# Ten clamps on ScalarE, attention steps at other chunks, and the tail passes first in the last chunk

### What does this kernel compute?

```python
def reference(x, weight_gen, moe_w_in, moe_w_out, moe2_w_in, moe2_w_out):
    w = softmax(weight_gen, axis=-1)                         # 8 heads, 7 taps
    out = einsum('bshk,bskhg->bshg', w, rows_s_minus_6_to_s(x))   # zero padded
    t = out.reshape(B * S, 192)
    h = t @ moe_w_in                                         # 192 -> 2048
    g = where(h >= 1, h, where(h <= -1, 0, (h + 1) ** 2 / 4))
    t = g @ moe_w_out                                        # 2048 -> 192
    h = t @ moe2_w_in
    return (h - tanh(h)) @ moe2_w_out
```

### What does the change do?

In the first three Halves, ten of the 24 clamps (chunks 1, 3, 5, 7 of the first two, chunks 3 and 5 of the third) are computed by ScalarE as relu(1 - relu(0.5 - h/2)), as the kernel could already do for chunks named in `clamp_on_act`; that clamp now stands right behind the chunk's ReLU, ahead of the previous chunk's high part. The last four softmax steps of tile 1, which stood ahead of the first Half, stand in its first chunk. The softmax of tile 2 moves from the third Half to the second, its first two mixing steps from the fourth to the third, and the rest, the flip and the turn move two chunks forward; the softmax steps of tile 3 are spread over chunks 3 to 7 of the fifth Half. In the very last chunk the two passes into `sum_tail` come first, the tails are folded ahead of the transposes of the main part, the copy of the main sum is cut into two, and ScalarE and VectorE exchange the halves of the result that they copy.

```diff
@@ -159,7 +159,7 @@
         flat_main_ready = sem("flat_main_ready")
         flat_ready = sem("flat_ready")
         flat_stored = sem("flat_stored")
-        last_main_summed = sem("last_main_summed")
+        last_tail_summed = sem("last_tail_summed")
         last_main_ready = sem("last_main_ready")
         last_tail_ready = sem("last_tail_ready")
         result_ready = [sem(f"result_ready{half}") for half in range(2)]
@@ -246,21 +246,23 @@
         SPLITS_NEXT = ((0, 2), (0, 3), (1, 0), (1, 1))
         PRODUCTS = range(SOFTMAX_STEPS, SUM_STEPS)
         HALVES = [
-            Half(FIRST, Tile(0, 0), 0, 0, sums=SECOND, new_weights=True, attention=attend(TILE1, PRODUCTS, range(1, 8)),
+            Half(FIRST, Tile(0, 0), 0, 0, sums=SECOND, new_weights=True, clamp_on_act=(1, 3, 5, 7),
+                 attention=attend(TILE1, SOFTMAX[2:], (0, 0, 0, 0)) + attend(TILE1, PRODUCTS, range(1, 8)),
                  turn=TILE1, turn_products=tuple(zip((4, 5, 6, 7), PRODUCTS)),
                  splits=((0, 1, 2), (1, 1, 3), (3, 2, 0), (4, 2, 1), (5, 2, 2), (6, 2, 3), (7, 3, 0))),
-            Half(FIRST, Tile(0, 0), 1, HC, sums=SECOND, new_weights=True,
+            Half(FIRST, Tile(0, 0), 1, HC, sums=SECOND, new_weights=True, clamp_on_act=(1, 3, 5, 7),
                  turn=TILE1, turn_at=(3, 4), turn_products=tuple(zip((0, 1, 2), PRODUCTS[4:])),
+                 attention=attend(TILE2, SOFTMAX, (2, 3, 6, 6, 7, 7), exp=5),
                  splits=((0, 3, 1), (1, 3, 2), (2, 3, 3), (4, 4, 0), (5, 4, 1), (6, 4, 2), (7, 4, 3))),
-            Half(FIRST, TILE1, 0, 2 * HC, mid=Tile(0, 0), mid_sums=SECOND,
-                 attention=attend(TILE2, SOFTMAX, (0, 1, 3, 3, 4, 5), exp=2),
+            Half(FIRST, TILE1, 0, 2 * HC, mid=Tile(0, 0), mid_sums=SECOND, clamp_on_act=(3, 5),
+                 attention=attend(TILE2, MIXING[0:2], (6, 7)),
                  splits=((0, 5, 0), (1, 5, 1), (3, 5, 2), (7, 5, 3))),
             Half(SECOND, Tile(0, 0), 0, 3 * HC, new_weights=True,
-                 attention=attend(TILE2, MIXING[0:8], range(8)),
+                 attention=attend(TILE2, MIXING[2:10], range(8)),
                  splits=tuple((q, 6 + q // PARTS, q % PARTS) for q in range(2 * PARTS))),
-            Half(FIRST, TILE1, 1, 4 * HC, flip=TILE2, flip_at=4,
-                 attention=attend(TILE2, MIXING[8:], (0, 1, 2, 3, 4)) + attend(TILE3, SOFTMAX, (5, 5, 7, 7, 7, 7), exp=6)),
-            Half(SECOND, Tile(0, 0), 1, 5 * HC, new_weights=True, mid=TILE1, turn=TILE2, turn_at=(4, 5),
+            Half(FIRST, TILE1, 1, 4 * HC, flip=TILE2, flip_at=2,
+                 attention=attend(TILE2, MIXING[10:], (0, 1, 2)) + attend(TILE3, SOFTMAX, (3, 4, 6, 6, 7, 7), exp=5)),
+            Half(SECOND, Tile(0, 0), 1, 5 * HC, new_weights=True, mid=TILE1, turn=TILE2, turn_at=(2, 3),
                  attention=attend(TILE3, MIXING[:2], (0, 1))),
         ]
         for c in range(1, TILES - 1):
@@ -458,18 +460,22 @@
 
                 hi, lo = act_hi[q % 4], act_lo[q % 4]
                 pe.wait_ge(act_hi_ready, n + 1)
+                if n == 2 * CH * TILES - 1:
+
+                    nc.tensor.matmul(tail[:, :], down_tail[m][:, c, :], hi[:, :], start=False, stop=False)
+                    pe.wait_ge(act_lo_ready, n + 1)
+                    nc.tensor.matmul(tail[:, :], down_tail[m][:, c, :], lo[:, :], start=False,
+                                     stop=True).then_inc(last_tail_summed, 1)
+                    nc.tensor.matmul(main[:, :], down_hi[m][:, c, :], hi[:, :], start=False, stop=False)
+                    nc.tensor.matmul(main[:, :], down_lo[m][:, c, :], hi[:, :], start=False, stop=False)
+                    nc.tensor.matmul(main[:, :], down_hi[m][:, c, :], lo[:, :], start=False,
+                                     stop=True).then_inc(down_done, 1)
+                    return
                 nc.tensor.matmul(main[:, :], down_hi[m][:, c, :], hi[:, :], start=first, stop=False)
                 nc.tensor.matmul(main[:, :], down_lo[m][:, c, :], hi[:, :], start=False, stop=False)
-                if n == 2 * CH * TILES - 1:
-
-                    pe.wait_ge(act_lo_ready, n + 1)
-                    nc.tensor.matmul(main[:, :], down_hi[m][:, c, :], lo[:, :], start=False,
-                                     stop=True).then_inc(last_main_summed, 1)
-                    nc.tensor.matmul(tail[:, :], down_tail[m][:, c, :], hi[:, :], start=False, stop=False)
-                else:
-                    nc.tensor.matmul(tail[:, :], down_tail[m][:, c, :], hi[:, :], start=first, stop=False)
-                    pe.wait_ge(act_lo_ready, n + 1)
-                    nc.tensor.matmul(main[:, :], down_hi[m][:, c, :], lo[:, :], start=False, stop=final)
+                nc.tensor.matmul(tail[:, :], down_tail[m][:, c, :], hi[:, :], start=first, stop=False)
+                pe.wait_ge(act_lo_ready, n + 1)
+                nc.tensor.matmul(main[:, :], down_hi[m][:, c, :], lo[:, :], start=False, stop=final)
                 nc.tensor.matmul(tail[:, :], down_tail[m][:, c, :], lo[:, :], start=False,
                                  stop=final).then_inc(down_done, 1)
 
@@ -488,18 +494,22 @@
                 if step < SUM_STEPS - 1:
                     last.then_inc(product_turned, 1)
 
+            def fold_tails():
+
+                pe.wait_ge(fold_ready, 1)
+                pe.wait_ge(last_tail_ready, 1)
+                for j in range(J):
+                    bank, jj = hidden[j // (J // 2)], j % (J // 2)
+                    nc.tensor.matmul(bank[:, jj * D + P:(jj + 1) * D], tail_area[:, j * P:(j + 1) * P],
+                                     fold[:, :], start=True, stop=True)
+
             def turn_output(half):
 
-                bank = hidden[half]
+                pe.wait_ge(last_main_ready, half + 1)
                 for jj in range(J // 2):
                     j = half * (J // 2) + jj
-                    nc.tensor.transpose(bank[:, jj * D:jj * D + P], end_main[:, j * P:(j + 1) * P], identity[:, :])
-                if half == 0:
-                    pe.wait_ge(last_tail_ready, 1)
-                for jj in range(J // 2):
-                    j = half * (J // 2) + jj
-                    last = nc.tensor.matmul(bank[:, jj * D + P:(jj + 1) * D], tail_area[:, j * P:(j + 1) * P],
-                                            fold[:, :], start=True, stop=True)
+                    last = nc.tensor.transpose(hidden[half][:, jj * D:jj * D + P], end_main[:, j * P:(j + 1) * P],
+                                               identity[:, :])
                 last.then_inc(output_turned, 1)
 
             def run(ph, before):
@@ -529,8 +539,7 @@
                 before = ph
             for q in range(HC - LAG, HC):
                 down(before, q)
-            pe.wait_ge(fold_ready, 1)
-            pe.wait_ge(last_main_ready, 1)
+            fold_tails()
             for half in range(2):
                 turn_output(half)
 
@@ -588,11 +597,14 @@
             def end_last():
 
                 n = J // 2
-                act.wait_ge(last_main_summed, 1)
-                nc.scalar.activation(end_main[:, :], sum_main[FIRST][:, :], ACT.Copy).then_inc(last_main_ready, 1)
-                act.wait_ge(output_turned, 1)
-                nc.scalar.activation(result[:, 0:n, :].rearrange("p j d -> p (j d)"), hidden[0][:, 0:n * D],
-                                     ACT.Copy).then_inc(result_ready[0], 1)
+                act.wait_ge(down_done, 2 * CH * TILES)
+                for half in range(2):
+                    cols = slice(half * n * P, (half + 1) * n * P)
+                    nc.scalar.activation(end_main[:, cols], sum_main[FIRST][:, cols],
+                                         ACT.Copy).then_inc(last_main_ready, 1)
+                act.wait_ge(output_turned, 2)
+                nc.scalar.activation(result[:, n:J, :].rearrange("p j d -> p (j d)"), hidden[1][:, 0:n * D],
+                                     ACT.Copy).then_inc(result_ready[1], 1)
                 act.wait_ge(result_ready[1], 1)
                 store_last(act, 1)
 
@@ -615,15 +627,15 @@
                         nc.scalar.activation(c[:, :], h[:, :], ACT.Relu, bias=0.5, scale=half).then_inc(curve_ready, 1)
                     else:
                         nc.scalar.activation(c[:, :], h[:, :], ACT.Tanh).then_inc(curve_ready, 1)
+                    if q in ph.clamp_on_act:
+
+                        act.wait_ge(curve_ready, n + 1)
+                        nc.scalar.activation(c[:, :], c[:, :], ACT.Relu, bias=1.0, scale=-1.0).then_inc(clamp_ready, 1)
                     if ph.kind == FIRST and q > 0:
                         hi(ph, q - 1)
                     if q == 0 and before is not None and before.kind == FIRST:
                         hi(before, HC - 1)
                     if ph.kind == FIRST:
-                        if q in ph.clamp_on_act:
-
-                            act.wait_ge(curve_ready, n + 1)
```

(11 more changed lines are left out.)

### Where does the old version spend its time?

The page is one execution under the profiler, slowest core; times in us unless marked ns, Lnnn a source line. Parts: engine busy times, 40 slices in busy tenths (PEclk is TensorE's granted clock), DMA queues, the critical chain, the costliest instruction groups (busy, mean ns, idle before and its releaser), DMA issues.

```text
span 1209.0 us, 15887 instructions
## 1 busy us (share of the span) xinstructions
PE 1188.1 (98%) x5266; PEld 978.5 (81%) x5266; DVE 1039.4 (86%) x1713; ACT 793.3 (66%) x1426; POOL 42.9 (4%) x43
## 2 busy tenths in 40 slices
PE   8989899999999999999999999999999999999998
PEld 6868688888888888878888888888888888888877
DVE  8999798898988989799898988979899898977765
ACT  5876566666666666666666666666666666667754
POOL 4432000000000000000000000000000000000000
PEclk9989999999999999999999999999999999999999
DMA  8320102011020101102011020110101010000001
GB/s 231 98 61 5 46 14 50 5 19 41 14 51 10 22 32 17 47 15 50 1 19 44 14 51 7 18 40 14 50 13 30 22 19 9 14 14 6 9 1 27
DMA packets 112422, 37.74 MB, mean 31 GB/s; under 512 B 101338, under 2 KB 107990, under 8 KB 112340
## 3 DMA queue, kind: packets, MB, share of 16 engines
q1 hardware_dynamic: 112196, 36.54, 12.8%
q10 hardware_dynamic: 144, 0.20, 0.0%
HBM read 24.89 MB, written 6.29 MB: 26 GB/s over the span
## 4 chain that ended last, share of the span: by engine, by line
PE 44%; DVE 38%; ACT 10%; issue 5%; SPq 2%; DMA 1%; ACTq 0%; DVEq 0%
PE hidden L442 21%; DVE act_lo L790 10%; DVE act_full L802 7%; DVE act_full L819 5%; PE sum_main L472 4%; PE sum_tail L473 4%; ACT act_hi L604 4%; PE sum_main L462 4%; PE sum_main L461 4%; PE sum_tail L470 4%; DVE mixed L724 3%; DVE product L719 3%; DVE curve L799 3%; SPq L353 2%; ACT curve L628 2%
## 5 line engine op out<-in xcount | busy, mean ns | idle before, releaser
L604 ACT ACTIVATE act_hi<-act_full 128x512 fp32r<-128x512 f32 x512 | 323.2, 632 | 347.0 <-DVE act_full L802 244.3
L790 DVE TENSOR_TENSOR act_lo<-act_full,act_hi 128x512 fp32r<-128x512 f32 x512 | 349.5, 687 | 116.5 <-ACT act_hi L604 113.0
L442 PE MATMUL hidden<-in_hi,up_hi 128*128 128x512 f32 x512 | 201.1, 393 | 7.6 <-DVE in_tail L759 6.1
L442 PE MATMUL hidden<-in_tail,up_tail_hi 128*128 128x512 f32 x512 | 200.0, 391 | 3.4 <-DVE in_tail L744 3.4
L472 PE MATMUL sum_main<-act_lo,down_hi 128*128 128x512 f32 x511 | 200.3, 392 | 2.4 <-DVE act_lo L790 1.8
L442 PE MATMUL hidden<-in_lo,up_hi 128*128 128x512 f32 x512 | 199.8, 390 | 1.5 <-DVE in_lo L741 1.5
L462 PE MATMUL sum_main<-act_hi,down_lo 128*128 128x512 f32 x512 | 199.7, 390 | 0.0
L442 PE MATMUL hidden<-in_tail,up_tail_lo 128*128 128x512 f32 x512 | 199.7, 390 | 0.0
L461 PE MATMUL sum_main<-act_hi,down_hi 128*128 128x512 f32 x512 | 199.7, 390 | 0.0
L442 PE MATMUL hidden<-in_hi,up_lo 128*128 128x512 f32 x512 | 199.6, 390 | 0.0
L473 PE MATMUL sum_tail<-act_lo,down_tail 128*128 128x512 f32 x512 | 199.5, 390 | 0.0
(11 more groups left out here) (93 smaller groups left out, 1068.3 us busy)
## 6 DMA issues: line engine op xcount, KB each, us to landing
x_win<-in_x SPq DMA_DIRECT2D x14, 960.0 KB
out<-raw_up SPq DMA_DIRECT2D x360, 16.0 KB, 1.5
in_lo<-result SPq DMA_DIRECT2D x224, 16.0 KB, 1.8
raw_down<-in_moe_w_out SPq DMA_DIRECT2D x8, 384.0 KB, 4.6
raw_up<-in_moe_w_in SPq DMA_DIRECT2D x8, 256.0 KB, 3.5
raw_up_tail<-in_moe_w_in SPq DMA_DIRECT2D x16, 128.0 KB, 4.2
logits<-in_weight_gen SPq DMA_DIRECT2D x16, 112.0 KB, 2.3
end_main<-result SPq DMA_DIRECT2D x112, 16.0 KB, 1.8
```

Source lines behind the costliest of these rows:

```text
L442: last = nc.tensor.matmul(bank[:, :], w[m][:, c * P:(c + 1) * P], v[m][b][:, :], start=k == 0, stop=k == 4)
L604: nc.scalar.activation(act_hi[q % 4][:, :], act_full[q % 2][:, :], ACT.Copy).then_inc(act_hi_ready, 1)
L790: nc.vector.tensor_tensor(act_lo[q % 4][:, :], act_full[q % 2][:, :], act_hi[q % 4][:, :].bitcast(FP32), ALU.subtract).then_inc(act_lo_rea ...
```

### How long did it take before?

| | before |
|---|---|
| median of 3 runs | 1211.44 us (1210.7 to 1211.54) |
| profiled execution, its own time | 1210.8 us |
| its span | 1209.0 us |
| PE busy | 1188.1 us (98%) |
| DVE busy | 1039.4 us (86%) |
| ACT busy | 793.3 us (66%) |
| POOL busy | 42.9 us (4%) |
| mean granted TensorE clock | 0.996 of full speed |

### Faster or slower?

The edit hardly moved the run time (-0.3%).

The changed kernel takes 1208.01 us (median of 10 runs, 1207.01 to 1209.19) against 1211.37 us for the kernel before on the same chips; the ratio is 0.997, 95% interval 0.9961 to 0.9978. That is 3.4 us or 0.3% faster: the way that was forecast, but a third of the forecast 9.7 us and above the stated range.

The account below looks back on a forecast made before the run. TensorE, busy for 98% of the span, was taken as the bound, so only its gaps could be won; -4.5 - 5 - 0.7 + 0.5 = -9.7 us gave 1201.7 us, range 1197.0 to 1207.0 us.

Parts of the forecast that it names:

- first gap: Tile 0's second network waits 5.2 us for input VectorE delivers late; worth 7.2 us, 4.5 us expected back.
- second gap: Wait of 2.8 us on the tail of tile 2's input; flip and turn two chunks earlier win 5 of 6.3 us.
- the end: After the last matmul: the tail copy leaves the path and the last store is issued about 0.7 us earlier.
- the first chunk: Start of the kernel: a later first chunk, set at 0.5 us against the gain.
- The step: First three Halves: ten clamps leave VectorE, an estimated 7 us less work; ScalarE nearly full; 4.5 us expected back.
- the danger that ScalarE would fall behind: Rival, first three Halves: TensorE waits as before, second gap returns; 1212.5 us with one more us of stall; slower 0.03.
- The added mixing step: VectorE, ahead of `mid` at the first gap: costs about 1 us against the clamps' 7 us of work removed.

### Why was the prediction right in its direction and wrong in its size?

The forecast was 1201.7 us, by four terms: 4.5 us back at a first gap, 5 us at a second, 0.7 us at the end, 0.5 us lost in the first chunk. The kernel took 1208.01 us.

**The second gap: right, and the whole of the gain.** The forecast said that tile 2's input came too late because its flip and turn (the steps on VectorE and ScalarE that make the mixed tile the first network's input) stood where the second network's input is made, and that two chunks earlier they would be clear of it. Two chunks earlier, the waits of 2.8 us on its tail and 1.5 us on its low part disappear, with the slow clock behind them, and TensorE gains 6.5 us there; 5 had been forecast. With flip, turn and the attention steps around them put back two chunks later and all else left changed, the kernel takes 1211.43 us, ratio 0.9997 to the kernel before (0.9987 to 1.0006). This is the main cause of the measured outcome. That it was the meeting with the other input's work, and not lateness alone, was not tried apart.

**The first gap: wrong, and the largest miss.** The step said that ten clamps less on VectorE would let it deliver the second network's input 4.5 us earlier, at the price of a nearly full ScalarE. Instead TensorE waited for 6.5 us instead of 5.2 us, and with the slow matmuls behind it lost 2.2 us in the profiled execution; three other profiled kernels with the same work up to there waited for 6.5 to 6.6 us and lost 0.8 to 1.1 us. VectorE's amount of work was not what held these Halves: it had idle time in them after the change (busy for 7.42 of 10 us at 45 to 55 us, where ScalarE is busy for 9.38), and TensorE was only 0.1 us earlier at the third Half (54.55 against 54.64 us; 0.4 to 0.6 us in the other three). The work itself was overrated too: the ten clamps took 4.3 us off VectorE (busy for 1033.5 us against 1037.8 with them back), where 7 had been estimated. What holds them is the round from one ReLU to the next, which passes through ScalarE's own order (ReLU, clamp, high part, square, a weight split). A clamp on VectorE runs beside ScalarE's high part; a clamp on ScalarE stands in the row. Against the same kernel with all ten clamps on VectorE, a clamp on ScalarE brings a chunk from 2.84 to 2.71 us where GpSimd had held VectorE's clamp up (chunk 1 of the second Half), and makes a chunk longer where it had not: 2.24 to 2.67 us in chunk 3 of the second Half, 2.43 to 2.71 us in chunk 3 of the third. With all ten back on VectorE and the rest as changed the kernel takes 1207.89 us, the same. The forecast named the danger that ScalarE would fall behind, but as a matter of how full it is, and gave it a small part.

**What really made those chunks long.** The split of a weight piece on ScalarE releases a GpSimd subtraction of 1.30 us, and VectorE's next clamp, started 0.4 us into it, ends only 0.28 us after it: 1.14 us instead of 0.43. The forecast saw the 1.14 us and took it for work to be moved. In the kernel before, with GpSimd's operations cut short (and the weights' low parts left out), the median clamp takes 426 instead of 914 ns, the fourth Half starts 7.5 us earlier, and the kernel takes 1200.15 us. So the waits were to be removed where they arise, at GpSimd. The Trainium skill, page "SBUF — State Buffer", section "Who interferes with whom", says of a VectorE instruction that runs in a mode with two ports, as tensor_scalar can, that it contends with GpSimd: whichever issues first holds the shared pair of ports for its whole instruction while the other is blocked. The trace agrees for the clamps: all 16 that took longer than 0.43 us in the kernel before started during a GpSimd subtraction and ended 0.28 or 0.29 us after it. VectorE's maxima were not held up. In the changed kernel they took 677 to 692 ns each, also the one that started at 30.32 us, with 1.24 us of a GpSimd subtraction still to come. Some mixing products were held up (1.45 instead of 0.95 us at 30.93 us in the changed kernel). None of VectorE's subtractions for the low part started during a GpSimd subtraction, so the traces do not tell for them.

**The added mixing step: near in size, but worthless to undo.** About 1 us had been set for it. It put off the second network's input by 0.68 us. With it moved one chunk later, out of the way, the wait fell by 0.6 us, and TensorE came out of the gap 2.0 us earlier than in the changed kernel's trace and 0.6 to 1.0 us earlier than in the other three; yet the kernel took 1207.94 us.

**The term that was missing: a closed gap is partly given back.** In a steady tile TensorE's own work takes 72.53 us, but the tile takes 73.0 us once TensorE has to wait for VectorE and ScalarE in it. While TensorE stands in a gap, VectorE catches up. In the kernel before, after the second gap, VectorE's subtraction h - tanh(h) started 2.8 us behind the chunk's first up matmul (Half 8, chunk 0); this grew to 4.8, 5.2, 6.0, 6.4 and 7.0 us at every fourth Half after it. For the first four of these tiles TensorE never had to wait (72.53 us each; it was busy for all of the 360 us from 155 to 515 us). Only in the fifth did it begin to stall (73.15 us), and all but the last of the tiles after it took 72.9 to 73.3 us. The changed kernel has a lag of 6.8 us at once, and the stalls with it. Its timeline shows the first of them, 2.72 us between two chunks instead of 2.27:

```profile
162.31 0.39 PE L444 MATMUL hidden<-in_hi,up_hi 128*128 128x512 f32 x1
...
164.46 0.50 PE L478 MATMUL sum_main<-act_lo,down_hi 128*128 128x512 f32 x1 [0.18 <-DVE act_lo L802]
...
165.03 0.40 PE L444 MATMUL hidden<-in_hi,up_hi 128*128 128x512 f32 x1
```

So 4.30 us of lead at Half 8 were 2.61 us at Half 64. It came out alike in the kernel with the old end, which is equal up to the last chunk: 5.65 us of lead at Half 8 were 3.49 us at Half 64. That VectorE's work is what limits these tiles was shown directly: with two of the six sums of each later tile cut short on VectorE and TensorE's work untouched, the kernel takes 1202.01 us, and TensorE's time per tile falls from 73.07 to 72.67 us. "TensorE is busy for 98%, so only its gaps can be won" was the wrong reading: the stalls hardly show as idle time (TensorE was busy for 292.37 of 293 us with them, and did 1286 matmuls where it does 1294 without), and at the end of a long stretch without gaps VectorE, busy for 86% of the span, sets the pace.

**The end: wrong by its size.** A gain of 0.7 us was forecast because the tail copy leaves the path. It does, but the main part's copies and transposes are now the last, and the transposes queue behind eight fold matmuls (1.08 us from 1201.48). The last store is issued 0.4 us earlier after the last down matmul starts (2.66 instead of 3.07 us), but only 0.15 us behind the other store instead of 0.69, and takes 2.74 instead of 2.42 us to the end of the span. The three profiled kernels with the old end took 2.4 us for this, the five with the new one 2.7 us; that the shorter distance of the two stores is the reason was not tried alone. Left are 0.1 us; with the old end put back the kernel takes 1207.54 us (ratio 0.9965, 0.9953 to 0.9978, beside 0.997).

**The first chunk: right in size, without effect.** 0.5 us had been set against the gain for a later first chunk. TensorE was 0.93 us later at chunk 4 of the first Half. 0.39 of it was there at chunk 0, which says little, as that chunk starts anywhere from 13.11 to 13.74 us in the eight profiles. From chunk 0 to chunk 4 it took 6.69 us in the kernel before and 7.23 us in the changed one, with a wait for VectorE of 1.7 instead of 1.1 us. All was made up at the next chunk (24.05 against 24.15 us): the kernel before waited there for 0.8 us for a low part, the changed one did not. The rest was not traced.

**The sum.** -6.5 + 2.2 + 1.7 - 0.1 = -2.7 us, the difference of the two profiled spans; the medians differ by 3.4 us. With all clamps back the wait at the first gap is 6.0 us and so still longer than before: 0.68 us of that is the added mixing step, and 0.25 us comes from chunks 0 to 6 of the third Half (17.75 against 17.50 us). Which of the moved softmax steps makes these chunks longer is open, as their placing was not tried alone. Open too is why the slow clock lasted longer in the changed kernel's trace than in three others with the same wait.

### What carries over to other kernels?

Follow one chunk through the engines and add up the serial round before moving work to an engine with idle time: what counts is whether the operation ran beside something there, and what it stands behind here. When a gap on the busiest engine is closed, look at the lag of the engine that feeds it behind the gap: if the gap had been giving that engine time to catch up, part of the gain is only borrowed and comes back as stalls. And what a slow clock adds behind a gap is read from several traces, not from one. And if an operation takes 1.14 us in some places and 0.43 us in others, ask first what runs beside it in the long ones.

### What did the runs show of the hardware that was not expected?

The granted clock falls during a long wait and stays low for some microseconds after it. In the kernel before, PE resumed at 78.84 us and ran at 1.2 GHz (0.50) until shortly before 83 us; in the changed kernel it resumed at 80.10 us and ran at 0.50 up to 86 us. From 83 to 86 us the kernel before, first row, did 14 matmuls and the changed one, second row, 9:

```profile
83.00:86.00 3.00, 3.00 (x14) 2.44 (x13) 2.71 (x5) 1.95 (x4) 1.36 (x1) 1.00 0.79 215
```

```profile
83.00:86.00 3.00, 3.00 (x9) 2.35 (x8) 2.68 (x4) 1.89 (x4) 0.00 (x0) 0.50 0.57 166
```

In the changed kernel the clock came back at 86 us:

```profile
85.00:86.00 1.00, 1.00 (x4) 0.81 (x3) 0.92 (x2) 0.96 (x2) 0.00 (x0) 0.50 0.62 136
86.00:87.00 1.00, 1.00 (x5) 0.83 (x5) 0.17 (x1) 0.45 (x1) 0.96 (x1) 1.00 0.87 273
```

The length of the slow stretch does not follow from the length of the wait. With waits of 6.5 to 6.6 us the mean granted clock between 70 and 95 us was 0.80 in the changed kernel and 0.86 in three others with the same work up to there, and 0.86 as well in the kernel before with its wait of 5.2 us. So one trace of each kernel does not tell what a longer wait costs here: TensorE lost 2.2 us in one and 0.8 to 1.1 us in three.
